# Top-384 routing inside a three-part kernel: coarse thresholds without a test, uneven counting halves, slots placed early

**Profile.** One profiled execution on the slowest core, in us unless ns is written; L12 is line 12 of the kernel. 1 busy time (PEld: TensorE's weight loads), 2 busy tenths in 40 slices (PEclk: granted clock), 3 DMA queues, 4 the chain that ended last, 5 costly groups with the idle time before them and its releaser, 6 DMA issues.

```text
span 955.3 us, 15745 instructions
## 1 busy us (share of the span) xinstructions
PE 815.8 (85%) x5831; PEld 784.9 (82%) x5831; DVE 427.9 (45%) x833; ACT 375.5 (39%) x662; POOL 325.2 (34%) x245
## 2 busy tenths in 40 slices
PE   6999999602231199999999999999999999999996
PEld 5989898502221199999999999999999999999995
DVE  5777777386667414323423332332431432342331
ACT  4666666345444014323323332332432432332332
POOL 4677777360000216124324422512702612431001
PEclk9999999755555599999999999999999999999999
DMA  9999997211000002112110310301211111100000
GB/s 181 175 185 196 182 170 146 94 66 66 0 0 0 26 25 67 67 51 67 67 50 5 127 40 9 111 31 39 66 66 49 66 66 49 66 0 25 1 1 25
DMA packets 126802, 64.98 MB, mean 68 GB/s; under 512 B 102448, under 2 KB 119856, under 8 KB 126768
## 3 DMA queue, kind: packets, MB, share of 16 engines
q1 hardware_dynamic: 123696, 55.09, 25.6%
q0 software_dynamic: 3072, 9.44, 3.0%
HBM read 55.07 MB, written 9.44 MB: 68 GB/s over the span
## 4 chain that ended last, share of the span: by engine, by line
PE 82%; issue 8%; DVE 5%; ACT 2%; SPq 1%; DMA 1%; DVEq 1%; POOL 0%; ACTq 0%; POOLq 0%
PE psum L1291 21%; PE psum L1293 21%; PE psum L1292 21%; PE psum L1097 3%; PE psum L1149 3%; PE psum L1180 2%; PE psum L1195 2%; PE psum L1134 2%; PE psum L1249 2%; PE psum L1158 1%; PE psum L1188 1%; PE psum L1126 1%; PE psum L1301 1%; SPq L419 1%; ACT junk_a L722 1%
## 5 line engine op out<-in xcount | busy, mean ns | idle before, releaser
L1079 DVE SCALAR_TENSOR_TENSOR psum<-rg,psum 128x384 f32<-128x384 f32 x128 | 72.0, 563 | 155.3 <-ACT rg L756 155.3
L756 ACT ACTIVATE rg<-psum,three 128x384 f32<-128x384 f32 x128 | 74.5, 582 | 153.0 <-PE psum L1293 153.0
L1291 PE MATMUL psum<-yh,w_high 128*128 128x384 f32 x384 | 130.7, 340 | 0.9
L1291 PE MATMUL psum<-w_high,gh 128*128 128x384 f32 x384 | 128.4, 334 | 0.3 <-DVE gl L1082 0.3
L1293 PE MATMUL psum<-yh,w_low 128*128 128x384 f32 x384 | 128.5, 335 | 0.0
L1292 PE MATMUL psum<-yl,w_high 128*128 128x384 f32 x384 | 128.5, 335 | 0.0
L1293 PE MATMUL psum<-w_high,gl 128*128 128x384 f32 x384 | 128.3, 334 | 0.0
L1292 PE MATMUL psum<-w_low,gh 128*128 128x384 f32 x384 | 128.3, 334 | 0.0
L614 POOL DMA_INDIRECT out_dram<-ys,ids x24 | 24.0, 1001 | 256.8 <-ACT ys L771 252.2
L1069 DVE SCALAR_TENSOR_TENSOR hl<-psum,hh 128x384 fp32r<-128x384 f32 x64 | 35.7, 558 | 166.9 <-ACT hh L746 166.9
L1082 DVE SCALAR_TENSOR_TENSOR gl<-psum,gh 128x384 fp32r<-128x384 f32 x128 | 71.4, 558 | 72.4 <-ACT gh L760 72.4
(11 more groups left out here) (183 smaller groups left out, 1785.0 us busy)
## 6 DMA issues: line engine op xcount, KB each, us to landing
raw<-in_moe_w_dram SPq DMA_DIRECT2D x16, 1536.0 KB, 6.4
f_in<-in_f_logit_dram SPq DMA_DIRECT2D x24, 192.0 KB, 4.2
k_in<-in_k_dram SPq DMA_DIRECT2D x24, 192.0 KB, 4.7
q_in<-in_q_dram SPq DMA_DIRECT2D x24, 192.0 KB, 5.1
v_in<-in_v_dram SPq DMA_DIRECT2D x24, 192.0 KB, 4.3
x_rows<-x_nat SPq DMA_DIRECT2D x24, 192.0 KB, 3.9
raw<-in_moe_w_in_dram SPq DMA_DIRECT2D x12, 256.0 KB, 4.0
raw<-in_moe_w_out_dram SPq DMA_DIRECT2D x12, 256.0 KB, 3.1
```

The costliest lines, as they stand in the source:

```text
L756: act.activation(rg[:, j % 2, :], banks[j % 3][:, 0:CAP], ACT.Relu, bias=three[:, 0:1]).then_inc(r_done, 1)
L1079: dve.scalar_tensor_tensor(out=bank, in0=rg[:, j % 2, :], scalar=6.0, in1=bank, op0=ALU.min, op1=ALU.mult).then_inc(gg_done, 1)
L1291: pe.matmul(bank, high, rhs_high, start=start, stop=False)
```

**Timings so far.**

| what | value |
|---|---|
| median of 3 runs | 956.94 us (955.23 to 959.58) |
| the profiled execution's own time | 957.17 us |
| its span in the profile | 955.3 us |
| PE busy | 815.8 us (85%) |
| DVE busy | 427.9 us (45%) |
| ACT busy | 375.5 us (39%) |
| POOL busy | 325.2 us (34%) |

**Reference program.**

```python
logits = x @ w_gate                      # 3072 x 8
order = np.argsort(-logits.flatten())
for idx in order:
    tok, e = idx // E, idx % E
    if assigned[tok] >= 0 or counts[e] >= cap:   # cap = 384
        continue
    assigned[tok] = e; counts[e] += 1
for e in range(E):
    mask = assigned == e
    out[mask] = np.maximum(x[mask] @ w1[e], 0.0) @ w2[e]
h = x @ w_in
out = (h * np.clip(h + 3.0, 0.0, 6.0) / 6.0) @ w_out
```

**Modification.** Five edits, all in routing:

1. **Coarse rounds.** The first three rounds (`COARSE`) are written out, without a test and without a loop, and search 6 digits of 8 (`COARSE_STEPS`); the threshold's last 8 bits are left zero, so that it lies at or a little below the exact one. Then the test is made, and the exact loop (8 digits, 7 passes) runs as before. The flag is loaded into a register once per round that is run, and a pass that is skipped only compares the register.
2. **Counts in 11 and 13 tiles.** VectorE counts 1408 columns, ScalarE 1664. In PSUM the values leave one tile free behind the eleventh, so that each engine reads banks of its own; the small results move from bank 6 to bank 7.
3. **The widening.** The first six tiles are widened by VectorE, in two instructions of three tiles, the other 18 by ScalarE as before, all without waiting for a test.
4. **Slots in the turns.** A second matmul, with the matrix `order`, counts the places within a tile in the same pass as `choice_counted`. VectorE works the slots out after every test (`judge`), while TensorE turns; what was done after the loop up to `in_block` now stands there. The last tile's transpose waits until VectorE has read `order_ps`.
5. **The end.** `parts`' first half and the last seven of the 24 `in_column` tiles are made by ScalarE (a distance by Abs, then Relu(1 - distance)). The first expert's gathered rows are turned block by block, each as its own DMA lands.

```diff
-ND = NTOK // 2
+ND = 11 * P
+HOT_DVE = 17
+COARSE = 3
+COARSE_STEPS = 6
...
-        v_dve, v_act = psum[:, 0:ND], psum[:, ND:NTOK]
+        v_dve, v_act = psum[:, 0:ND], psum[:, ND + P:NTOK + P]
...
+            widen_rest(0)
+            for r in range(COARSE):
+                act.wait_ge(v_turned, r + 1)
+                for i in range(COARSE_STEPS):
+                    count(i, (COARSE_STEPS - 1) * r + i)
+                widen_rest(r + 1)
...
+            act.wait_ge(placed, 1)
+            act.mul(parts[:, :, 0, :], in_block[:, :, :], lane[:, 0:1]).then_inc(parts_done, 1)
+            for n in range(HOT_DVE, NT):
+                done = act.activation(away[:, P * (n - HOT_DVE):P * (n - HOT_DVE) + P], columns[:, :], ACT.Abs, scale=-1.0,
+                                      bias=column_of[:, n:n + 1])
...
+                dve.wait_ge(v_made, r + 1)
+                for tiles in (slice(0, PART // 2), slice(PART // 2, PART)):
+                    wide, narrow = widening(tiles)
+                    dve.tensor_copy(wide, narrow).then_inc(v_wide_first, 1)
+            def judge(r):
...
+                dve.tensor_tensor_scan(flat(incl[:, :, :]), flat(steps_to[:, :, :]), count_ps, 0.0, ALU.add,
+                                       ALU.subtract).then_inc(placing, 1)
+                dve.wait_ge(order_counted, k + 1)
+                dve.tensor_tensor(flat(incl[:, :, :]), flat(incl[:, :, :]), order_ps, ALU.add).then_inc(placing, 1)
...
             choose(0)
-            with dve.Fori(0, ROUNDS) as r:
-                dve.engine_nop().then_inc(flag_ready, 1)
-                with dve.If(over_flag(dve) != 0):
-                    search(r)
+            for r in range(COARSE):
+                search(r, COARSE_STEPS, 0)
+            over = dve.alloc_register()
+            judge(COARSE)
+            with dve.Fori(COARSE, COARSE + ROUNDS) as r:
+                with dve.If_ne(over, 0):
+                    search(r, STEPS, SKIPPED)
+                    judge(r + 1)
+            dve.sem_inc(placed, 1)
+            for n in range(HOT_DVE):
...
-            for c in range(3):
-                x_turn(0, c)
+            for t in range(3):
+                pe.wait_ge(xs_loaded[t], 16)
+                for c in range(3):
+                    last = pe.transpose(banks[x_bank(0, c)][:, P * t:P * t + P], xs[:, t, P * c:P * c + P], ident[:, :])
```

More of the change, by code:

```diff
@@ new lines, in count, with flag_known @@
+            def count(i, next_bits):
+                if i:
+                    act.wait_ge(bits_ready, next_bits)
+                key = bits if i else first_key
+                act.activation(junk_a[:, :], v_act, ACT.Sign, scale=-1.0, bias=key[:, 1:2].bitcast(F32),
+                               accum_out=count_a).then_inc(counted, 1)
+            def flag_known(r):
+                act.wait_ge(flag_ready, r - COARSE + 1)
+                act.sem_inc(passed, 1)
+                load_flag(act, over)
@@ L977, in search @@
+                dve.sem_inc(passed, 1)
+                load_flag(dve, over)
+            def search(r, steps, skipped):
                 dve.wait_ge(v_turned, r + 1)
-                for i in range(STEPS):
-                    m = STEPS * r + i
+                for i in range(steps):
+                    m = steps * r + i - skipped
+                    keys = (steps - 1) * r + i - skipped
                     if i:
-                        dve.wait_ge(bits_ready, (STEPS - 1) * r + i)
+                        dve.wait_ge(bits_ready, keys)
```

239 lines of the change are left out of this document (129 added, 110 removed).

**Predicted.** The path through routing ahead of the first expert was taken as the bound, the experts' block only shifting. Steps 15.8, counts 3.4, turns 3.5, end 2.4 and gathered rows 0.7 sum to 25.8 us off 957.17: 931.4 us, range 928 to 938.

**After the run.** The edit saved 2.8% of the run time.

The changed kernel takes **930.76 us** (median of four runs, 928.6 to 932.73), against 956.85 (955.23 to 959.58) for the kernel before, measured beside it. The ratio is 0.9724, 95% interval 0.9688 to 0.976. The profiled execution took 929.09 us (its span is 927.3), 28.1 us under the 957.17 of before's profiled execution. The forecast was 931.4 us in 928 to 938.

What follows compares the result with a forecast made beforehand.

Steps and rivals of the forecast that it cites:

- Rounds and steps: Routing searches: four rounds stay, 26 steps instead of 32; six removed steps of 2.63 us give 15.8 us.
- the narrower count: Search steps: counting 11 and 13 tiles ends VectorE's count earlier, 0.13 us per step over 26 steps, 3.4 us.
- the lower bound: Narrower counts: if ScalarE's result needs 0.08 us longer than 0.04 to reach VectorE, only 0.05 per step, 1.3 us.
- Turns: Transposes between searches: earlier start and no gap, 0.75 us in three turns, 1.3 in the first; 3.5 us, bounds 2.0 and 4.2.
- 0.54 and then 24 transposes at the half clock make 5.8: Later turns: TensorE starts 0.54 us after `vm`'s end, without gap, and the first count comes at 5.8 us.
- The stall beside GpSimd: First two rounds: VectorE stalls beside GpSimd's splits stay as many, its two copies being new targets; 1 us either way.
- The end: Last `vm` to the reduction of the ids: 13.5 us instead of 15.9, gain 2.4 us, bounds 3.5 and -1.8.
- The gathered rows: Ahead of the first expert: six of nine transposes done before the last DMA lands, gain 0.7 us, bounds 0.3 and 0.9.
- The clock behind the first expert: Start of the experts: 1 to 3.5 us at half speed before; change put at zero, 1 us either way.
- the fifth round: Rival in routing: a coarse threshold brings a further exact round, costing 28.1 us, 959.5 us in all; chance 0.03.
- a code fetch: Rival at VectorE's jumps over the longer loop body: 12 waits of 5.1 us, 61 us, 993 us in all; chance 0.03.
- the end did gain: Its rival: the end gains nothing, skipped passes costing the full 1.4 us plus the collision, 935.6 us; chance 0.10.

Runs made afterwards that it cites:

- the repeated run: The changed kernel measured once more with no edit: 932.05 us, ratio 0.9736 to the kernel before.
- after: The changed kernel as first measured and profiled, against the kernel before: 930.76 us, ratio 0.9724.
- the last two kernels: Changed kernel with ScalarE making all widening copies, first exact round under its own condition, four coarse rounds: 921.83 us; the same plus ten idle transposes ahead of turns: 919.25 us.

**Why the prediction was right, point by point.**

The median fell within 0.7 us of the forecast, and that closeness is in part luck: the profiled execution gained 28.1 us where the sum said 25.8, and the executions scatter by 4 us. What the sum had wrong cancels in part: in the profile the turns gave 2.2 us too much and the choices 0.9, the searches 1.1 too little.

- **Rounds and steps.** Four rounds, 26 steps, as worked out. The searches gained 18.09 us where 19.2 were forecast. Two sizes were off. A step is 2.52 and not 2.50, so the narrower count gives 0.11 per step, 2.8 us and not 3.4, as the run with 12 and 12 tiles shows; the reason is that ScalarE's result needs 0.10 us to VectorE and not 0.04 (the lower bound had allowed 0.12). And the searches hold 1.7 us of delays where they held 1.2 before: 1.5 beside GpSimd's splits, 0.2 in the late count of round 3.
- **Turns.** The mechanism held: start 0.45 after `vm` (0.54 forecast, as a copy takes 0.36 and not 0.46), no gap, slots covered with 1.07 us to spare. A free turn got shorter by 1.1 at one clock (7.2 to 6.1), not 0.75: 0.46 by the earlier start, 0.38 by the gap, and some 0.2 since the 24 transposes stand in one piece. The turn into round 2 gained nothing, so two turns of 1.1 give the 2.2 that three of 0.75 were to give, which is luck. What failed is the step "0.54 and then 24 transposes at the half clock make 5.8": that was priced at one clock level, while the clock rises within the turn. The rows could have told: 18 transposes take 4.10 us in the earlier trace rows, where the granted clock is 0.50, and 3.69 in the earlier trace rows, which the prediction took for the half clock too and of which 0.6 us lie at the full one. All four turns gave 5.7 us, above the upper bound of 4.2. By the windows, 1.6 us of the three later turns lay at the full clock before and 3.6 after. That is 2.0 of their 4.26 us. In the repeated run it was only 0.7 us, so there the clock took back 0.9 of what the order gave.
- **The stall beside GpSimd.** The copies were named as new targets. Both were hit in round 2's turn, 2.00 us for the two, which so gained nothing at one clock (7.1 before and after). Other stalls went away, 0.87 in the choices. The Trainium skill's rule (page "SBUF — State Buffer", Who interferes with whom), that the later of the two waits entirely, fits the second copy: it started 0.06 us after a split of 1.27 and took 1.43 instead of 0.36, 1.1 lost. The first lost 0.3 more, ahead of that split.
- **The end.** 13.55 us for 13.5, `placed` at 9.0 for 9.1, the slots through at 3.98 for 4.4 (the loop with its load took 0.4 more than the 4.6 put down, which cancels that), a skipped pass 0.69 for 0.7, the collision 0.93 for 1.1, and ScalarE's share as late as VectorE's, where it was put 0.5 ahead: it ends at 295.48, VectorE's columns at 295.43.
- **The gathered rows.** 0.75 for 0.7.
- **The clock behind the first expert** stays 3.2 us at the half level, within the 1 to 3.5 read from before, where the same reading gives 3.1 (334.19 to 337.33):

```profile
306.18:309.42 3.24, 3.24 (x10) 3.24 (x11) 0.00 (x0) 0.00 (x0) 2.09 (x3) 0.50 0.44 124
```

From the first expert's start to the end it is 621.1 us in both, so the zero put for this term held. It was luck in part: over all the profiles here this stretch lasts 3.0 to 6.0 us, and the time from the first expert to the end 620.8 to 622.4. The prediction's clock term also looked at the experts only; the clock inside the turns, which gave 2.5 us (2.0, and 0.5 in the first turn), had no term at all.
- **The bounds.** The upper ends of the terms with 1 us each for clock and stalls add to 31.0 and not 31.2, which changes nothing.

Of the rivals, the fifth round didn't come, no wait of the size of a code fetch (5.11 us in the earlier trace rows) shows at a jump in the kernels' ends, and the end did gain: 2.34 us from `vm` to the reduction.

**What to carry to other kernels.**

A short dense burst on TensorE after a quiet stretch has no fixed price: measure its length and the granted clock in its window together, and compare kernels at one clock level before crediting an edit. The same goes for the start of a long dense block behind it. A loop of passes that do nothing is still paid for in each pass; put one test around all of them. Handing an engine's work to VectorE paid here only where GpSimd was silent, and a collision can hide that another engine's share is just as late.

**What the runs showed of the hardware.**

- In turns of 24 transposes the granted clock rises from 0.5 to 1.0 at a different moment each time: none to 1.4 us of a turn lie at the full clock without added work, which is worth as much as most edits here, and made up the 2.7 us between two profiled executions of one kernel. The rises of one profile lay 23.9 us apart in after and in the last two kernels, whatever the distance of the turns.
- Six transposes in each search step left the clock where it was (0.55 against 0.54), and ten in a row ahead of a turn brought its rise forward, by 1.9, 0.9 and 0.4 us in three turns of one profile.
- A skipped pass of the same few instructions took 0.52 us where the body jumped over was two copies shorter, and 0.69 otherwise; the cause is open.
- A 128x384 broadcast copy on VectorE takes 0.36 us alone and took 1.43 beside a GpSimd split of 1.27. A result from ScalarE is used on VectorE 0.10 us after its end at the earliest, one from VectorE itself after 0.04.
